# Phi's positive part as q plus max(-q, 0), summed on GpSimd instead of computed on ScalarE

### What does this kernel compute?

```python
def phi(x):
    return np.where(x > 0, x, np.exp(x) - 1.0) + 1.0
q_p = phi(q)
mem_ret = np.einsum('bhsd,bhde->bhse', q_p, M_prev)
mem_norm = np.einsum('bhsd,bhd->bhs', q_p, z_prev)[..., None] + 1e-06
mem_out = mem_ret / mem_norm
g = 1.0 / (1.0 + np.exp(-beta))[None, :, None, None]
return (g * mem_out + (1 - g) * local).astype(np.float32)
```

### What does the change do?

max(q, 0) is no longer an activation of ScalarE. GpSimd adds q to phi_exp while that still holds max(-q, 0), and q + max(-q, 0) = max(q, 0) goes into phi (phi_line). This add stands after the product by z and before round_vm with its wait for the value products; for the first pair it stands ahead of the loop. ScalarE's exponential in place, which overwrites max(-q, 0), now waits until GpSimd has read it.

```diff
--- before.py
+++ after.py
@@ -424,6 +424,14 @@
                 ph = phi[:, u].rearrange("p t (a d) -> p (t a) d", a=2)
                 pool.tensor_tensor(ph, ph, f_nat[:, u, :].rearrange("p (x o) -> p x o", o=1).to_broadcast([P, 2 * QT, D]), ALU.mult).then_inc(phi_scaled, 1)
 
+            def phi_line(p):
+                u = p % 2
+                pool.wait_ge(q_negated, p + 1)
+                if p >= 2:
+                    pool.wait_ge(turned[TAIL], p - 1)
+                q = nat[:, u, QT * P:2 * QT * P].rearrange("p (t c) -> p t c", t=QT)
+                pool.tensor_tensor(phi[:, u], q, phi_exp[:, :, :], ALU.add).then_inc(phi_line_done, 1)
+
             def phi_sum(p):
                 u = p % 2
                 pool.wait_ge(phi_line_done, p + 1)
@@ -434,6 +442,7 @@
             pool.tensor_scalar(qk[:, 0, EDGE:QCOLS], qk[:, 0, EDGE:QCOLS], -0.125, 1.0, ALU.mult, ALU.mult).then_inc(first_scaled, 1)
             pool.wait_ge(qk_loaded[0], 16)
             pool.tensor_scalar(qk[:, 0, 0:EDGE], qk[:, 0, 0:EDGE], -0.125, 1.0, ALU.mult, ALU.mult).then_inc(q_scaled, 1)
+            phi_line(0)
             for g in range(1, PAIRS + 2):
                 if is_pair(g - 1) and g >= 2:
                     scale_q(g - 1)
@@ -449,6 +458,8 @@
                     lo_weights((g - 9) // 2, 1)
                 if is_pair(g - 2):
                     phi_by_z(g - 2)
+                if is_pair(g - 1) and g >= 2:
+                    phi_line(g - 1)
                 if is_pair(g - 1):
                     round_vm(g - 1)
                 if is_pair(g - 2):
@@ -797,15 +808,8 @@
                 q = nat[:, u, QT * P:2 * QT * P].rearrange("p (t c) -> p t c", t=QT)
                 act.activation(phi_exp[:, :, :], q, ACT.Relu, scale=-1.0).then_inc(q_negated, 1)
 
-            def positive_q(p):
-                u = p % 2
-                if p >= 2:
-                    act.wait_ge(turned[TAIL], p - 1)
-                q = nat[:, u, QT * P:2 * QT * P].rearrange("p (t c) -> p t c", t=QT)
-                act.activation(phi[:, u], q, ACT.Relu).then_inc(phi_line_done, 1)
-
             def exp_q(p):
-                act.wait_ge(q_negated, p + 1)
+                act.wait_ge(phi_line_done, p + 1)
                 act.activation(phi_exp[:, :, :], phi_exp[:, :, :], ACT.Exp, scale=-1.0).then_inc(phi_exp_done, 1)
 
             def x_round(c, phase):
@@ -860,7 +864,6 @@
             gate_exponents()
             exp_last(0)
             negative_q(0)
-            positive_q(0)
             exp_q(0)
             for g in range(2, PAIRS + 2):
                 if is_pair(g - 3):
@@ -869,8 +872,6 @@
                 if is_pair(g - 4):
                     low_rows(g - 4)
                     low_first(g - 4)
-                if is_pair(g - 2) and g > 2:
-                    positive_q(g - 2)
                 if is_pair(g - 3):
                     round_chunk(g - 3, C00)
                 if is_pair(g - 2) and g > 2:
```

### Where does the old version spend its time?

The page is one execution under the profiler, slowest core; times in us unless marked ns, Lnnn a source line. Parts: engine busy times, 40 slices in busy tenths (PEclk is TensorE's granted clock), DMA queues, the critical chain, the costliest instruction groups (busy, mean ns, idle before and its releaser), DMA issues.

```text
span 1022.1 us, 13951 instructions
## 1 busy us (share of the span) xinstructions
PE 1009.8 (99%) x5184; PEld 815.7 (80%) x5184; DVE 632.6 (62%) x1170; ACT 315.5 (31%) x744; POOL 173.4 (17%) x255
## 2 busy tenths in 40 slices
PE   6999999999999999999999999999999999999998
PEld 3676666678888888888998888888888888888897
DVE  5888888898554434534555567754655655555565
ACT  6999999993312112111222323001000100100000
POOL 5677888760000000000000000000000000000000
PEclk8999999999999999999999999999999999999999
DMA  5444444403320000000000222001000100100010
GB/s 186 135 146 135 152 138 149 127 24 95 103 83 1 1 1 1 0 0 0 1 1 1 78 90 90 11 1 42 0 0 0 41 0 0 41 0 0 0 42 21
DMA packets 22163, 49.50 MB, mean 48 GB/s; under 512 B 5201, under 2 KB 5345, under 8 KB 22113
## 3 DMA queue, kind: packets, MB, share of 16 engines
q1 hardware_dynamic: 21968, 48.84, 14.7%
q10 hardware_dynamic: 144, 0.00, 0.0%
HBM read 44.04 MB, written 4.79 MB: 48 GB/s over the span
## 4 chain that ended last, share of the span: by engine, by line
PE 98%; ACT 1%; DVE 0%; DMA 0%; issue 0%; POOL 0%; DVEq 0%; ACTq 0%
PE ps L603 39%; PE ps L617 19%; PE ps L625 19%; PE ps L486 5%; PE ps L568 3%; PE ps L525 3%; PE ps L481 2%; PE ps L489 1%; PE ps L559 1%; PE ps L531 1%; PE ps L577 1%; PE ps L585 1%; PE ps L517 1%; PE ps L542 1%; PE ps L589 1%; DMA qk<-qk_t 0%
## 5 line engine op out<-in xcount | busy, mean ns | idle before, releaser
L603 PE MATMUL ps<-x_hi,w 128*128 128x512 f32 (+1 forms) x1280 | 362.8, 368 | 0.0
L603 PEld LDWEIGHTS ps<-x_hi,w 128*128 128x128 f32 x1280 | 232.9, 189 | 41.0
L603 PE MATMUL ps<-x_lo,w 128*128 128x512 f32 (+1 forms) x640 | 235.4, 368 | 0.0
L617 PE MATMUL ps<-h_hi,w 128*128 128x512 f32 (+1 forms) x640 | 181.3, 368 | 0.0
L625 PE MATMUL ps<-w,h_hi 128*128 128x512 f32 x576 | 177.7, 390 | 0.0
L603 PEld LDWEIGHTS ps<-x_lo,w 128*128 128x128 f32 x640 | 120.5, 188 | 19.9
L1098 DVE CAST h_hi<-act_tmp 128x512 fp32r<-128x512 f32 (+1 forms) x160 | 64.1, 401 | 110.4 <-PE ps L617 58.6
L617 PEld LDWEIGHTS ps<-h_hi,w 128*128 128x128 f32 x640 | 116.0, 188 | 19.9
L845 ACT ACTIVATE act_tmp<-ps 128x512 f32<-128x512 f32 (+1 forms) x80 | 44.4, 555 | 276.6 <-PE ps L603 276.6
L625 PEld LDWEIGHTS ps<-w,h_hi 128*128 128x128 f32 x576 | 107.2, 188 | 21.6
L617 PE MATMUL ps<-h_lo,w 128*128 128x512 f32 (+1 forms) x320 | 117.7, 368 | 0.0
(11 more groups left out here) (122 smaller groups left out, 1147.4 us busy)
## 6 DMA issues: line engine op xcount, KB each, us to landing
nat<-nat_in SPq DMA_DIRECT2D x16, 768.0 KB, 4.3
qk<-qk_t SPq DMA_DIRECT2D x15, 608.0 KB, 4.6
stage<-w_in SPq DMA_DIRECT2D x32, 256.0 KB, 2.7
stage<-w_out SPq DMA_DIRECT2D x32, 256.0 KB, 3.0
out<-rows_out SPq DMA_DIRECT2D x18, 256.0 KB, 2.1
r_rows<-r_dram SPq DMA_DIRECT2D x32, 128.0 KB, 2.7
r_rows<-r_dram SPq DMA_DIRECT2D x32, 16.0 KB, 2.7
qk<-qk_t SPq DMA_DIRECT2D x1, 352.0 KB, 4.9
```

The source lines that it names most:

```text
L603: mm = pe.matmul(ps[:, bank:bank + width], w[:, n, wp, 0, cols], xp[:, m, 0:width], start=(m == 0 and part == 0), stop=(m == KM - 1 and pa ...
L617: mm = pe.matmul(ps[:, Y_AT + 512 * m:Y_AT + 512 * m + width], w[:, n, wp, 1, cols], hp[:, n % 2, 0:width], start=(n == 0 and part == 0), ...
```

### How long did it take before?

| what | kernel before |
|---|---|
| time, median of 3 runs | 1024.64 us (1024.05 to 1025.13) |
| the profiled execution's own time, its span | 1023.88 us, 1022.1 us |
| TensorE busy, whole span | 1009.8 us (99%) |
| busy in 100 to 150 us: TensorE, VectorE, ScalarE, GpSimd | 49.95, 44.23, 46.58, 42.65 us |
| granted TensorE clock, 0 to 10 / 10 to 50 / 50 to 100 us | 1.00 / 0.91 / 1.00 |
| idle of GpSimd in 50 to 200 us before round_vm, for TensorE's products | 29.0 us in 11 waits, longest 3.4 us |
| chain that ended last | 98% TensorE, 1% ScalarE |

### What was expected?

TensorE was taken to set the pace in the attention stage, with ScalarE's chain critical at the first pair. 1024.6 us + 1.0 us for the first pair, 15 rounds unchanged, gave 1025.6 us, range 1024.2 to 1027.0.

### Did it help?

The kernel needs nearly the same time, 0.18% more.

| | kernel before | kernel after |
|---|---|---|
| median of 22 runs each, same chips | 1024.19 us (1022.58 to 1025.19) | 1026.12 us (1024.89 to 1027.03) |
| profiled execution, its span | 1023.88 us, 1022.1 us | 1026.28 us, 1024.5 us |
| granted TensorE clock, 6 to 34 us | 0.88 | 0.82 |

The ratio is 1.0018 with a 95% interval of 1.0012 to 1.0024: the kernel is 1.9 us slower. The time lies inside the stated range, 0.5 us above the forecast of 1025.6 us; the forecast loss was 1.0 us, on a time before of 1024.6 us.

What follows compares the result with a forecast made beforehand.

Steps and rivals of the forecast that it cites:

- steady round: Attention round after the first pair: ScalarE loses 0.74 us, which becomes idle time before a wait for TensorE; gain 0.
- its new add ends 0.6 us before the value products: Steady round on GpSimd: the 1.56 us add fits into a 2.18 us wait, 0.6 us left over; cost 0.
- The term of 1.0 us for the first pair: First pair's ScalarE chain: the exponential waits for GpSimd's add until 12.45, against 11.43; 1.0 us lost once.
- GpSimd would be late behind it and harm nobody: Pair 0: GpSimd runs 2 to 3 us late and makes that up in idle time before TensorE asks.
- the rival: Idle near 13 us holds TensorE's clock low 3 us longer: another 1.5 us, 1027.1 in all; chance of slower 0.15.
- 15 rounds unchanged: Attention rounds other than the first pair's: no change in time, 0 us in the sum.

### Why the prediction held, and what it sized wrong

**The main cause is the first pair.** The kernel became 1.9 us slower, and one add of sixteen, the one for pair 0, makes nearly the whole of it. The kernel before with only that add moved to GpSimd takes 1026.04 us, 1.0017 of before, and the changed kernel with only that add back on ScalarE 1024.60 us, 1.0003. The full change has 1.0018. At pair 0 no other work hides the phi chain (max(-q, 0), max(q, 0) and the exponential): in its program order ScalarE has to finish phi's exponential before the score exponentials that TensorE waits for. That chain grew by 1.12 us in the trace, from 1.25 to 2.37 us.

**The prediction's steady round was right.** It said that the 0.74 us taken off ScalarE come out just ahead of a wait for TensorE and gain nothing; the trace after has 0.74 us of idle time at that place. It said that in a round in which GpSimd also takes the low part of half a weight tile, its new add ends 0.6 us before the value products it then waits for; 0.64 us of the wait were left in the round read (0.35 to 0.95 us in the six of them). Of the 13 rounds behind pair 2, eleven differ from before by 0.02 us or less.

**The term of 1.0 us for the first pair was too small.** It was worked out as one add of 1.55 us plus two hand-overs of 0.1 us in all, in place of 0.62 us. The chain grew by 1.12 us. The hand-overs cost what was said (0.07 and 0.02 us), but the exponential, which had 0.63 us of the chain when it followed another ScalarE instruction, has 0.74 us when it starts behind a wait. It is no slower (0.72 us before, 0.74 after, from start to end): before, it started at 11.34, 0.09 us ahead of the end of max(q, 0) at 11.43, and behind a wait that overlap is gone. With pair 0 put back on ScalarE it had 0.74 us too, since it still waited there until max(q, 0) was written. That GpSimd would be late behind it and harm nobody was right: 1.5 us late at pair 0's product by z, 3.0 us at the next split, and TensorE had no idle time in the round behind. At equal granted clock the kernel with only pair 0 moved is 1.3 us slower than before (1025.2 against 1023.9 us).

**The clock was named as the rival; it came, at a third of its price.** The prediction gave 1.5 us to a clock that stays low some 3 us longer, as the strongest way to a clear loss, and left it out of the likeliest case. TensorE's idle gap at pair 0 grew from 1.73 us to 2.97 us, and in the profiles the lower level lasted some 3.4 us longer (6.7 and 10.1 us). The mean granted clock of the span fell from 0.9968 to 0.9957 with the add for pair 0 on GpSimd (0.9959 with it alone there, 0.9967 with it back). At 0.4 us for each 0.001 that is 0.45 us. Since 0.001 of the span's mean is about 2 us at the lower level, one such microsecond cost some 0.2 us (an estimate from the slopes of 0.37 to 0.49), not the 0.5 us that the prediction's price takes: in part of the low stretch TensorE waits for VectorE and ScalarE anyway (16.93 to 18.47 us in the chain of the kernel after). In the two profiles it looked like 0.86 us, but the kernel with pair 0 back shows the same long round in its profile, behind a shorter first stretch: one execution each can't size it. Matmuls without a use in the gap brought the clock to 1.000 in ten of eleven runs and the time down to 1023.92 us. The Trainium skill ("TensorE: Matmul & The Clock Gate", section "What's actually happening") says that the clock is set by how busy TensorE was just before and that the place of the change varies between runs; both agree with these runs: the gap alone was filled and the clock rose, and the 33 runs of one and the same kernel before had mean clocks from 0.995 to 1.000.

**"15 rounds unchanged" failed in a few of them.** One is the round behind pair 0, by the clock. And in the six rounds in which GpSimd also takes the low part of half a weight tile, its new add still has 0.18 us or more to run when VectorE starts its small add into den, the denominators (in the other rounds 0.08 us or less, and nothing is seen). VectorE's add took 0.22 to 0.49 us instead of 0.18 and ended with GpSimd's add each time. Behind it, in VectorE's order, stands the low part of a turned chunk that TensorE needs; two rounds became 0.18 and 0.30 us longer, the others absorbed it; in front of the first of the two GpSimd was 0.3 us late as well. With those six adds back on ScalarE it took 0.18 us everywhere. This is worth some 0.4 us: at equal clock the kernel with only pair 0 back is at 1024.3 us, before at 1023.9. The traces say 0.54 us for the rounds of pair 2 to pair 15 in the kernel after and 0.17 us with pair 0 back. The prediction had looked at whether GpSimd finishes in time, and not at who works beside it.

The sum at these sizes is 1.3 + 0.45 + 0.4 = 2.15 us, against 1.9 us measured, with 0.6 us of interval to each side. The split of the time-based numbers is no finer than some 0.3 us, so the order of the two small terms is open. That the forecast came within 0.5 us has some luck in it: it started from 1024.6 us, the median of three runs, where 22 runs have 1024.2, and this made up for part of a loss that was put at half its size.

### What carries over to other kernels?

Work that moves off a busy engine pays only if the instruction behind it was not waiting already; look at what ends the wait of the next instruction, not at the engine's busy share. A pipeline's first pass has no slack: treat its chain apart from the steady round, and leave such a move out there (here one call for pair 0 makes the difference between 1.0018 and 1.0003). Not tried was the way around it, to put phi's exponential of pair 0 behind the score exponentials. When GpSimd gets an instruction, list what VectorE runs in that stretch, above all small ones that read two SBUF operands.

### What did the runs show of the hardware?

- A VectorE add with both operands in SBUF waited for the end of a GpSimd add that had started earlier. The ends of the two, in three rounds of the kernel after: 115.50 and 115.46, 143.22 and 143.19, 170.51 and 170.48 us. Work of VectorE with an operand in PSUM, and its reduction of phi_z (0.82 us beside GpSimd's add, 0.81 to 0.82 before), wasn't slowed. The longest such wait is in the kernel with only pair 0's add moved: beside GpSimd's split of V (18.03 to 19.57 us) the add into den took 0.99 us and ended at 19.61. The kernel before has one too, 0.33 us at pair 0, ended at 18.23 beside a split that ended at 18.20. The Trainium skill ("SBUF — State Buffer", section "Who interferes with whom") states this: a VectorE instruction with two SBUF inputs contends with a GpSimd instruction that reads SBUF, the contention is an exclusive lock, and the order of issue decides who is blocked. The trace agrees. That the two SBUF operands are the condition was not tested by itself here.
- The same kernel ran with different amounts of low clock from one execution to the next, worth 2 us in all: the kernel before took 1025.1 us in two runs at a mean granted clock of 0.995 and 1022.9 us in two at 1.000. In the profiles that show a low clock it lies between 13 and 25 us. Differences of 0.2% between two single profiles say nothing until the clock has been looked at.
- Twelve half-width matmul instructions (2.85 us) with no use at the start of the program kept the clock at its full level from there on in ten of eleven runs.
- The row of the granted clock doesn't show every slow matmul: it reads 1.00 over the first 10 us of both kernels, but the four 288-column matmuls at 5.93 us (6.21 before) took the same 2.26 us as those at a granted clock of 0.50.
- ScalarE's exponential on 128x640 elements began 0.09 us before the end of the activation ahead of it when nothing held it (11.34 against 11.43 us, before). When it had to wait for that activation's own semaphore it began 0.03 us behind its end (11.56 against 10.90 + 0.63 = 11.53 us, with pair 0 put back). It then has 0.74 us of the chain instead of 0.63.
